# The first pair's preparation reordered and the feed-forward's down products issued group by group

**Trace summary.** The page is one execution under the profiler, slowest core; times in us unless marked ns, Lnnn a source line. Parts: engine busy times, 40 slices in busy tenths (PEclk is TensorE's granted clock), DMA queues, the critical chain, the costliest instruction groups (busy, mean ns, idle before and its releaser), DMA issues.

```text
span 824.3 us, 13302 instructions
## 1 busy us (share of the span) xinstructions
PE 777.0 (94%) x4246; PEld 687.2 (83%) x4246; DVE 566.8 (69%) x967; ACT 490.7 (60%) x974; POOL 454.6 (55%) x403
## 2 busy tenths in 40 slices
PE   5899999999998889999999999994999999999994
PEld 4789899899996789999999999894788888888883
DVE  4788888888896778877887888875454454454441
ACT  3678878878897988688788777854232224232000
POOL 2335265265147687466567554426895659765600
PEclk9999999999999999999999999996999999999998
DMA  9797887985841940940890031074672536470200
GB/s 190 156 222 170 202 172 172 208 169 132 207 138 27 301 158 13 355 159 1 269 363 10 1 130 76 0 241 161 225 231 68 201 140 211 136 242 14 84 14 19
DMA packets 71843, 123.43 MB, mean 150 GB/s; under 512 B 33342, under 2 KB 36126, under 8 KB 67680
## 3 DMA queue, kind: packets, MB, share of 16 engines
q1 hardware_dynamic: 64176, 90.71, 41.2%
q10 hardware_dynamic: 5056, 25.56, 9.3%
q0 software_dynamic: 2544, 6.31, 2.0%
HBM read 60.26 MB, written 34.24 MB: 115 GB/s over the span
## 4 chain that ended last, share of the span: by engine, by line
PE 86%; ACT 4%; DVE 4%; POOL 2%; issue 2%; DMA 1%; SPq 0%; POOLq 0%; ACTq 0%; DVEq 0%
PE ps L1373 7%; PE ps L1471 5%; PE ps L1472 5%; PE ps L1470 5%; PE ps L1454 5%; PE ps L1456 5%; PE ps L1455 5%; PE ps L1616 4%; PE ps L1640 4%; PE ps L1641 4%; PE ps L1642 4%; PE ps L1618 4%; PE ps L1617 4%; PE ps L1361 4%; PE ps L1362 4%; PE ps L1385 4%
## 5 line engine op out<-in xcount | busy, mean ns | idle before, releaser
L774 POOL TENSOR_TENSOR split<-wraw,split 128x512 f32 (+1 forms) x112 | 140.3, 1290 | 53.4 <-ACT split L932 49.9
L932 ACT ACTIVATE split<-wraw 128x512 f32 (+1 forms) x128 | 68.8, 617 | 140.6 <-PE ps L1642 52.0
L1095 DVE TENSOR_TENSOR ptl<-ps,pth 128x512 fp32r<-128x512 f32 x144 | 98.8, 686 | 35.4 <-ACT pth L866 33.5
L751 POOL TENSOR_TENSOR hw<-hw,ha 128x384 f32<-128x384 f32 x64 | 65.2, 1018 | 77.0 <-ACT hw L944 77.0
L866 ACT ACTIVATE pth<-ps 128x512 fp32r<-128x512 f32 x144 | 86.6, 602 | 31.2 <-PE ps L1373 31.1
L1075 DVE TENSOR_REDUCE negmax<-ps 128x1 f32<-128x768 f32 x96 | 91.1, 949 | 7.6 <-PE ps L1362 7.6
L857 ACT ACTIVATE pr<-ps,negmax 128x768 f32<-128x768 f32 x96 | 86.8, 904 | 6.8 <-DVE negmax L1075 6.8
L1373 PE MATMUL ps<-cst,pr 128*128 128x128 f32 x576 | 88.4, 274 | 1.7 <-ACT pr L857 1.0
L1454 PE MATMUL ps<-xh,wih 128*128 128x384 f32 x256 | 86.9, 339 | 2.0 <-DVE hp L1131 2.0
L1456 PE MATMUL ps<-xh,wil 128*128 128x384 f32 x256 | 86.6, 338 | 0.0
L1455 PE MATMUL ps<-xl,wih 128*128 128x384 f32 x256 | 86.4, 338 | 0.0
(11 more groups left out here) (197 smaller groups left out, 1982.8 us busy)
## 6 DMA issues: line engine op xcount, KB each, us to landing
routed<-blank SPq DMA_DIRECT2D x33, 771.0 KB, 14.5
wraw<-in_moe_w ACTq DMA_DIRECT2D x24, 1024.0 KB, 5.4
wraw<-in_moe_w SPq DMA_DIRECT2D x8, 1024.0 KB, 5.9
operand<-qk_hi SPq DMA_DIRECT2D x31, 192.0 KB, 4.5
operand<-qk_hi SPq DMA_DIRECT2D x15, 384.0 KB, 5.0
operand<-qk_lo SPq DMA_DIRECT2D x30, 192.0 KB, 4.3
operand<-mask SPq DMA_DIRECT2D x14, 384.0 KB, 5.4
xg<-routed SPq DMA_DIRECT2D x19, 256.0 KB
```

Of the source, the lines that this page charges most:

```text
L774: pool.tensor_tensor(split_piece(E_LO[x], ring, k), wraw[:, x, i, :], split_piece(E_HI[x], ring, k).bitcast(F32), ALU.subtract).then_inc(e ...
L1095: dve.tensor_tensor(ptl[:, at:at + CW], ps[:, 4 + c % 2, :], pth[:, at:at + CW].bitcast(F32), ALU.subtract).then_inc(ptl_done, 1)
```

**Starting point.**

| | us |
|---|---|
| median of 3 runs | 825.92 |
| lowest, highest | 825.73, 828.38 |
| the profiled execution's own time | 826.13 |
| its span | 824.3 |
| PE busy | 777.0 (94%) |
| DVE busy | 566.8 (69%) |
| ACT busy | 490.7 (60%) |
| POOL busy | 454.6 (55%) |

**Reference program.**

```python
def _attn_ref(q, k, v, proj):
    scale = 1.0 / np.sqrt(D)
    q_bits = (np.einsum('bhsd,dk->bhsk', q, proj) > 0).astype(np.int64)
    k_bits = (np.einsum('bhsd,dk->bhsk', k, proj) > 0).astype(np.int64)
    mask = q_bucket[:, :, :, None] == k_bucket[:, :, None, :]   # buckets: the 6 bits read as a number
    scores = scale * np.matmul(q, k.transpose(0, 1, 3, 2))
    scores = np.where(mask, scores, -1000000000.0)
    attn = softmax(scores)
    return np.matmul(attn, v)

def _moe_ref(x, w_in, w_out, a, b):          # x: 1536 x 512, w_in: 512 x 2048
    h = x @ w_in
    h2 = h * h
    h3 = h2 * h
    P = a[0] + a[1] * h + a[2] * h2 + a[3] * h3
    Q = 1.0 + np.abs(b[0]) * np.abs(h) + np.abs(b[1]) * h2
    g = P / (Q + 1e-06)
    return (g @ w_out)
```

**Modification.** First pair: ScalarE and VectorE make `wproj` before they split q and k; nine products of the zeroed `wproj` tile with itself run on TensorE ahead of the first transposes, and ScalarE's part of `wproj` waits for them. The copy of k's high rows goes from ScalarE to POOL, ScalarE makes the bits before its remaining copy, one transfer of low rows gets a semaphore of its own that is waited for only at the fourth row tile, and one mask moves ahead of the first maximum.

Feed-forward: `down_all(n)` issues the nine down products (three tiles) of one group, five groups after its up products, for steps 0 to 13; the last two steps stay by tile. VectorE adds the three results of a step in one block. The weight pieces move to groups 8 to 15 of each sixteen, the last pair's split is made in two parts, and TensorE waits for the low part only ahead of the products that read it.

```diff
@@ -295,6 +295,8 @@
         first_hi = sem("first_hi")
         first_lo = sem("first_lo")
         first_own = sem("first_own")
+        s_late_lo = sem("s_late_lo")
+        warmed = sem("warmed")
         prep_pe = sem("prep_pe")
         prep_out = sem("prep_out")
         qk_split = sem("qk_split")
@@ -396,7 +398,7 @@
 
 
         BLANKS = [0, 24, 57, NROUTED]
-        PIECE_AT = [M4 + 2 + 5 * p_ // 4 for p_ in range(8)]
+        PIECE_AT = [2 * M4 + p_ for p_ in range(8)]
 
         def turn_bank(j):
 
@@ -475,7 +477,7 @@
 
         def op_landed(p, o):
 
-            return 96 * (p // 2 + 1) - (0 if p % 2 else (48, 16)[o])
+            return 96 * (p // 2 + 1) - (0 if p % 2 else (64, 16)[o])
 
         def operand_of(n, x):
 
@@ -484,6 +486,7 @@
         LATE_SCATTERS = {1: (), 2: (0, 1), 3: (2,), 4: (3,), 5: (4,), 6: (5,), 7: tuple(range(6, NSLOT_TILES))}
 
         NPSUM = NSTEP * M4
+        DOWN_LAG = M4 + 1
 
         def seed_of(n):
 
@@ -562,7 +565,7 @@
                 sp.wait_ge(first_hi, 4)
                 sp.dma_start(op[D:P, 2, :].bitcast(F32), hi[0:D, 1, :].bitcast(F32)).then_inc(s_op[0][0], 16)
                 sp.wait_ge(first_lo, 3)
-                sp.dma_start(op[D:P, 0, HALF:S].bitcast(F32), lo[0:D, 0, HALF:S].bitcast(F32)).then_inc(s_op[0][0], 16)
+                sp.dma_start(op[D:P, 0, HALF:S].bitcast(F32), lo[0:D, 0, HALF:S].bitcast(F32)).then_inc(s_late_lo, 16)
 
             def inverse_out(p):
 
@@ -701,20 +704,26 @@
                 pool.wait_ge(x_sum, p + 1)
                 pool.tensor_tensor(o_hi[:, :], o_hi[:, :], rb[:, :], ALU.mult).then_inc(x_norm, 1)
 
-            def split_x(p):
+            def split_hi(p):
 
                 pool.wait_ge(x_norm, p + 1)
                 if p == NPAIR - 2:
                     for o in range(2):
                         pool.wait_ge(s_op[1][o], op_landed(NPAIR - 1, o))
                 pool.tensor_copy(xh[p // KD][:, p % KD, :], o_hi[:, :]).then_inc(x_hi, 1)
+
+            def split_lo(p):
+
                 pool.wait_ge(x_hi, p + 1)
                 pool.tensor_tensor(xl[p // KD][:, p % KD, :], o_hi[:, :], xh[p // KD][:, p % KD, :].bitcast(F32), ALU.subtract).then_inc(x_lo, 1)
 
             for o in range(2):
                 pool.dma_start(pr_raw[o * D:(o + 1) * D, :], proj).then_inc(s_proj, 16)
             pool.wait_ge(first_hi, 3)
+            pool.wait_ge(proj_lo, 4)
             pool.tensor_copy(operands[0][0][0:D, 0:2, :], qk_hi[0][0:D, 0:1, :].bitcast(F32).broadcast_to([D, 2, S])).then_inc(first_own, 1)
+            pool.wait_ge(first_hi, 4)
+            pool.tensor_copy(operands[0][0][0:D, 2, :], qk_hi[0][0:D, 1, :].bitcast(F32)).then_inc(first_own, 1)
             split_v(0)
             split_qk(1, 0)
             split_qk(1, 1)
@@ -722,7 +731,8 @@
 
                 join_x(p)
                 norm_x(p)
-                split_x(p)
+                split_hi(p)
+                split_lo(p)
 
             for p in range(NPAIR):
                 if p >= 2:
@@ -756,7 +766,9 @@
                 if n == 3:
                     norm_x(NPAIR - 1)
                 if n == 4:
-                    split_x(NPAIR - 1)
+                    split_hi(NPAIR - 1)
+                if n == 5:
+                    split_lo(NPAIR - 1)
                 if n == 8:
                     ids = y[:, :, DM + 1:ROW].bitcast(I32).rearrange("p (b t) o -> p b (t o)", b=B)
                     pool.iota(ids, pattern=[[S, B], [1, NT]], base=0, channel_multiplier=NT).then_inc(ids_done, 1)
@@ -813,22 +825,25 @@
                     act.wait_ge(first_pe, 2 * half + x + 1)
                     act.activation(qk_hi[0][:, x, half * HALF:(half + 1) * HALF], ps[:, 2 * half + x, 0:HALF], ACT.Copy, scale=(0.125, 1.0)[x]).then_inc(first_hi, 1)
 
-            first_split(0)
             act.wait_ge(s_proj, 32)
-            act.wait_ge(zeroed, 1)
+            act.wait_ge(warmed, 1)
             for x in range(4):
                 rows = slice(x % 2 * D, (x % 2 + 1) * D)
                 act.activation(wproj[rows, x // 2 * 2, x * NBITS:(x + 1) * NBITS], pr_raw[rows, :], ACT.Copy).then_inc(proj_hi, 1)
+            first_split(0)
             first_split(1)
             act.wait_ge(s_const, 32)
             act.activation(sel[:, :], csel[:, :], ACT.Copy).then_inc(sel_made, 1)
-            act.wait_ge(first_hi, 4)
-            act.activation(operands[0][0][0:D, 2, :], qk_hi[0][0:D, 1, :].bitcast(F32), ACT.Copy).then_inc(first_own, 1)
+
+            def first_bits(half):
+
+                act.wait_ge(first_pe, 5 + 3 * half)
+                act.activation(bits[:, half, :], ps[:, 4 + half, 0:HALF], ACT.Sign, bias=cst[:, C_TINY:C_TINY + 1]).then_inc(first_act, 1)
+
+            first_bits(0)
+            first_bits(1)
             act.wait_ge(first_lo, 4)
             act.activation(operands[0][0][0:D, 3, :], qk_lo[0][0:D, 1, :].bitcast(F32), ACT.Copy).then_inc(first_own, 1)
-            for half in range(2):
-                act.wait_ge(first_pe, 5 + 3 * half)
-                act.activation(bits[:, half, :], ps[:, 4 + half, 0:HALF], ACT.Sign, bias=cst[:, C_TINY:C_TINY + 1]).then_inc(first_act, 1)
 
             def step(p, k):
 
@@ -1045,6 +1060,7 @@
             first_mask(0, 1, 0)
             first_mask(1, 0, 0)
             first_mask(1, 1, 0)
+            first_mask(0, 1, 1)
 
             def step(p, k):
 
@@ -1106,8 +1122,8 @@
                     inverses(r)
                 if s % 2 == 0 and s // 2 < NSCORE:
                     maxs(s // 2)
-                if s in (0, 2, 4):
-                    first_mask(*((0, 1, 1), (1, 0, 1), (1, 1, 1))[s // 2])
+                if s in (0, 2):
+                    first_mask(1, s // 2, 1)
                 for c in chunks_at(s):
                     lo(c)
 
@@ -1144,10 +1160,11 @@
             for n in range(NSTEP * M4):
                 s, m = n // M4, n % M4
                 powers(n)
+                if s >= 2 and m == DOWN_LAG % M4 - 1:
+                    for t in range(3):
+                        y_add(s - 2, t)
                 if n >= 1:
                     quotient(n - 1)
-                if m < 3 and s >= 2:
-                    y_add(s - 2, m)
             quotient(NSTEP * M4 - 1)
 
             chain = [0]
@@ -1309,8 +1326,6 @@
 
         @block.tensor
         def _(pe):
-            pe.wait_ge(s_ident, 16)
-
             def step(p, k):
 
                 m = prep_no(p, k)
@@ -1352,6 +1367,8 @@
                 if g == 0:
                     pe.wait_ge(first_own, 3)
                     pe.wait_ge(first_dve, 5)
+                if g == HT:
+                    pe.wait_ge(s_late_lo, 16)
                 if g == NT:
                     pe.wait_ge(first_dve, 8)
                 wait(pe, exp_done, g - 1)
@@ -1385,6 +1402,11 @@
                 pe.matmul(ps[:, 6, 0:HALF], vs[n % 2][:, kt, :], pth[:, cols], start=(kt == 0), stop=False)
                 pe.matmul(ps[:, 6, 0:HALF], vs[n % 2][:, kt, :], ptl[:, cols], start=False, stop=(kt == NT - 1)).then_inc(pv_done, 1)
 
+            pe.wait_ge(zeroed, 1)
+            for i in range(9):
+                mm = pe.matmul(ps[:, 7, :], wproj[:, 0, :], wproj[:, :, :].rearrange("p x n -> p (x n)"), start=True, stop=True)
+            mm.then_inc(warmed, 1)
+            pe.wait_ge(s_ident, 16)
             for k in range(4):
                 if k % 2 == 0:
                     pe.wait_ge((s_half, s_qk[0])[k // 2], 64)
@@ -1451,6 +1473,8 @@
                 cols = slice(half * HALF, (half + 1) * HALF)
                 for kt in range(KD):
                     f = slice(m * P, (m + 1) * P)
+                    if n == 2 * M4 and kt == KD - 1:
+                        pe.wait_ge(x_lo, NPAIR)
                     pe.matmul(bank, wh[:, kt, f], xh[bb][:, kt, cols], start=(kt == 0), stop=False)
                     pe.matmul(bank, wh[:, kt, f], xl[bb][:, kt, cols], start=False, stop=False)
                     mm = pe.matmul(bank, wl[:, kt, f], xh[bb][:, kt, cols], start=False, stop=(kt == KD - 1))
@@ -1473,6 +1497,23 @@
                 if part.stop == M4:
                     mm.then_inc(y_ready, 1)
 
+            def down_all(n):
+
+                s, m = n // M4, n % M4
+                qq = s // 4
+                if n % (4 * M4) == 0:
+                    pe.wait_ge(w_lo, 8 * (qq + 1))
+                pe.wait_ge(gl_done, n + 1)
+                for t in range(3):
+                    if s >= 1 and m == 0:
+                        pe.wait_ge(y_added, 3 * (s - 1) + t + 1)
+                    rows = slice(t * P, (t + 1) * P)
+                    pe.matmul(ps[:, 4 + t, :], gh[s % 2][:, m, rows], woh[qq % 2][:, m, :], start=(m == 0), stop=False)
+                    pe.matmul(ps[:, 4 + t, :], gh[s % 2][:, m, rows], wol[qq % 2][:, m, :], start=False, stop=False)
+                    mm = pe.matmul(ps[:, 4 + t, :], gl[s % 2][:, m, rows], woh[qq % 2][:, m, :], start=False, stop=(m == M4 - 1))
+                    if m == M4 - 1:
+                        mm.then_inc(y_ready, 1)
+
```

(9 more changed lines are left out.)

**After the run.** New time over old: 0.9906, so faster.

The changed kernel takes 819.64 us (median of 4, 818.95 to 819.94) against 825.91 before: a ratio of 0.9906, 95% interval 0.989 to 0.9922, or 6.3 us less. The profiled executions' spans are 824.3 and 817.6 us.

A forecast was written before the change was run, and what follows sets the result against it. The start was taken as bound by a dependency chain, the feed-forward body by TensorE, with only its ramp to gain. Start 2.3 + ramp 5.3 - tail 0.8 = 6.8 us off 825.92, about 819.2; range 816.5 to 823.5.

The forecast's parts named there:

- The ramp: Feed-forward stage's start: down products of group 0 between up groups from the sixth on remove waits and low clock, 5.3 us.
- 3.0 us of waiting for one low half: Feed-forward ramp: TensorE's wait for one low half of a group, expected to go entirely.
- the 2.0 us of waiting for a free bank: Feed-forward ramp: TensorE's three waits for VectorE to free a bank, of which about 1 us should go.
- the low clock behind the long wait: Feed-forward ramp: granted clock of 0.68 for 4 us after the long wait, 1.3 us expected to go.
- The body: Middle of the feed-forward stage: TensorE busy 16.00 of 16 us, VectorE 12.89, so reordering can give nothing.
- let the split in two parts help: Feed-forward ramp: the last pair's split in two parts takes POOL work out of the low half's way; no separate size.
- The end of the stage: Feed-forward tail: last three up groups follow one another without down products between, charged 0.8 us of loss.
- The start: Kernel's beginning, a chain of dependencies: first scores at about 14.5 us, 2.8 us earlier, 2.3 counted as surviving.
- the projection's low halves 2 us earlier: Kernel's start: the projection's low half ready about 2 us earlier, with the masks following it.
- a warm clock: Kernel's start: TensorE's products at a warm clock, part of the estimate of first scores at about 14.5 us.
- held by the transfers of the operand rows: Kernel's start: first scores held at about 14.5 us by transfers issued after a split that itself moves later.
- The strongest way to the other side: Start gains nothing; additions block and ScalarE's pieces make each of 16 steps wait some 0.7 us: about 832; slower: 0.03.

**Why the prediction was right.**

**The time.** 819.2 us was forecast (its own sum, 825.92 less 6.8, gives 819.1), 819.64 measured. The gain has one main cause: the feed-forward stage's ramp. From its first up product to the first turn of y (the transposes that follow the stage) the kernel took 262.4 us before and 257.4 after, and those 5.0 us came in every profile that has the whole feed-forward part, with the old start too. The new start gives the rest, 1.9 us in the profiles compared. In whole times the two are closer: the start alone made the kernel 2.6 us faster (823.67 against 826.24), the feed-forward part alone 3.4 (822.83).

**The ramp, forecast 5.3 us less 0.8 at the stage's end.** The forecast read three losses of TensorE there: 3.0 us of waiting for one low half, about 1 of the 2.0 us of waiting for a free bank, and 1.3 for the low clock behind the long wait. All three went: after, one wait of 1.0 us is left, and the clock is 1.00 in every window. The mechanism was right. The sum is 4.5 forecast against 5.0 measured, and that it came so close is in part luck, because three of its terms were off. The low clock lasted 3.4 us at half speed with TensorE busy, so it was worth 1.7 us; the forecast's 1.3 came from a window of 4 us that missed its beginning. The end cost 0.3 us instead of 0.8. And the body, put at nothing, became 0.8 us longer. These three nearly cancel (with all set right the sum is 4.6); the last 0.4 us to 5.0 isn't accounted for.

**The body, forecast to give nothing.** TensorE was full there before and after, so nothing was gained. But twelve of its steps take 200.96 us instead of 200.16. The down products by group make it: all ten profiles of kernels that have them show the longer time, and all four with down products by tile the shorter. By group TensorE changes between up and down products more often, eight times a step instead of six; that this is the reason isn't shown.

**Who did it.** The forecast gave the ramp to the down products issued by group and let the split in two parts help. The runs show two sufficient measures that overlap. Measured on kernels with the new start, the stretch fell by 3.1 us with the down products by group alone, by 3.4 with only the weight pieces moved and the split in two parts, and by 5.0 with all. The second works on the engine that TensorE waited for: POOL made the needed low half ahead of the last pair's low rows (1.86 us) instead of behind them, and the wait fell from 3.0 to 1.1 us with TensorE's order untouched. What the forecast did not see is that the other measure gains by the pieces' move. With down products by group and the pieces at their old place, TensorE waits 1.2 us for VectorE's first block of results (1.8 with the split in one part as well).

**The end of the stage, forecast 0.8 us of loss.** The wait ahead of the first turn of y went from 0.3 to 0.6 us. The direction was right, the size less than half.

**The start, forecast 2.8 us at the first scores and 2.3 at the end.** Measured 3.4 at the first scores and 1.9 at the first up product; with the start alone 2.6 in time. The size held, the reason only in part. The forecast had the projection's low halves 2 us earlier; they were done at 8.19 us instead of 10.40, but 1.3 of these 2.2 us came because the operations became shorter. With their old place behind the first splits and all else kept, the first scores came at 14.28 us and the kernel took 819.27: no difference beyond the spread. What made the low halves late before was that the fourth of VectorE's small operations took 1.47 us instead of 0.16 while GpSimd's copy ran beside it (8.91 to 10.36 us). The change has a line that holds the copy back until they are done. With that line alone in the kernel before, the four operations took 0.73 us instead of 2.03, and the kernel 825.31 us against 827.0. The first scores came 1.5 us earlier, 0.4 of it because the input landed earlier in that profile. The other 2 us to the changed kernel's scores are for the most part faster products on TensorE: six projection products start within 1.30 us instead of 2.09. The forecast's words for this were "a warm clock". The products' spacing of 0.32 us before is the one seen at half clock elsewhere in the trace, but the profile gives a granted clock of 1.00 there in both kernels, so that it is the clock is argued and not shown. The warm-up products do make the first products fast: with them the first four took 0.94 us, without them 1.63. But they also hold back ScalarE's work on the projection, to 6.53 us instead of 5.67 or 5.49, and without them the products become fast on the way as well, from 10.0 us in one profile and from 11.9 in the other. So the scores come at 14.1 and 14.9 us without them, against 13.9 to 14.4 with them, and the time is the same (819.44 and 819.0).

The Trainium skill, page "SBUF — State Buffer", section "Who interferes with whom", says that a VectorE instruction with two SBUF inputs contends with a GpSimd instruction that reads SBUF, through an interface that the two share. This case's trace agrees: the operation that took 1.47 us reads `pr_raw` and `wproj`, both in SBUF, and ended 0.04 us after the copy; apart they took 0.17 and 1.45 us. In the kernel before, the operation had started 0.02 us after the copy, and it was the one that became longer.

**Also wrong.** The forecast had the first scores held by the transfers of the operand rows, at 14.5 us. In the profile they are released by VectorE, which ends the fifth of its six masks at 13.73, and start at 13.87. And it had 0.5 us of the start lost because TensorE is nearly the limit afterwards. With the start's change alone nothing was lost: 2.9 us at the first scores and 2.9 at the first up product. In the changed kernel's profile 1.5 were lost, and the trace shows a clock at half for 10.2 us behind the scores, where the other two had 3.4. Kernels with this start, or nearly this one, had none, 3.4 or 10.2 us, and the first up product came at 262.2 to 262.7, 263.1 to 263.7, and 264.1 to 264.2 us. In one of these kernels, the one without the warm-up products, it was none in one profile and 3.4 us in another. Why it has the one or the other stays open: leaving the warm-up products out gave 817.95 us once and 819.44 against 819.0 the second time, and ten filler products ahead of the scores left a stretch of 3.4 us.

The strongest way to the other side, a body in which blocked additions and successive pieces cost every step 0.7 us, did not come about: TensorE has no wait in the body of the stage, and a step became 0.07 us longer.

**What to carry to other kernels.**

Where a stage whose limiting engine is full has a ramp, add up that engine's waits there and see who ends the longest: it can be filled with later work in smaller portions, or the late producer's own queue can be reordered, and the two gains overlap (3.1 and 3.4 us alone, 5.0 together). Count the low clock that can follow a wait over its whole length, 3.4 us here, and not by one window. Before an operation is moved because its group is slow, look at its instructions one by one: a mean of 0.5 us was three of 0.16 and one of 1.47, and the cure was one wait on another engine. Differences of 1 to 2 us in a kernel of 820 are better read from the length of a stage in the trace, which repeated within 0.1 us here, than from its whole time, which spread over 2 us and more.

**What the runs showed of the hardware that was not expected.**

- A VectorE operation on 64x6 values took 1.47 us instead of 0.16 while GpSimd copied 64x1536 values beside it, and the copy was not slowed (1.45 us either way).
- After a wait of TensorE of 3.0 us the granted clock was 0.5 for 3.4 us with TensorE busy, and products of 384 columns started 0.32 us apart instead of 0.17.
- Kernels with the same first part, or nearly the same, had no half clock behind their first scores, 3.4 us or 10.2 us of it; one and the same kernel had none in one execution and 3.4 us in another. At the next stage's start, 10.2 us of it cost 1.4 to 2.0 us against none.
- The same up and down products took 200.96 us for twelve steps when portions of 12 up and 9 down products alternated, and 200.16 when the down products came in portions of 12, with no wait of TensorE in either.
- Nine warm-up products made the first transposes faster (12 in 1.72 us instead of 2.86), held ScalarE's first work back (6.53 us instead of 5.67 or 5.49), and left the kernel's time the same within its spread (819.0 with, 819.44 without, side by side).
